# Running the first expert's first slot before the routing of all tokens is known

**Trace summary.** The page is one execution under the profiler, slowest core; times in us unless marked ns, Lnnn a source line. Parts: engine busy times, 40 slices in busy tenths (PEclk is TensorE's granted clock), DMA queues, the critical chain, the costliest instruction groups (busy, mean ns, idle before and its releaser), DMA issues.

```text
span 746.6 us, 15179 instructions
## 1 busy us (share of the span) xinstructions
PE 712.5 (95%) x5120; PEld 647.8 (87%) x5121; DVE 325.9 (44%) x641; ACT 297.8 (40%) x720; POOL 119.2 (16%) x189
## 2 busy tenths in 40 slices
PE   5999999999999999999999985999999999999994
PEld 5899999899999989999999984888888888888883
DVE  3578455412145525441211296735356553652110
ACT  3577445422045435442202351335346444642211
POOL 5111011200011111120000001122222222222111
PEclk9999999999999999999999995999999999999997
DMA  9595121310012322107000062536265744411110
GB/s 303 183 327 185 44 79 52 106 50 1 29 36 79 97 88 59 41 23 268 1 15 29 1 204 93 193 108 223 85 221 192 235 160 150 154 33 42 34 40 28
DMA packets 48061, 80.11 MB, mean 107 GB/s; under 512 B 5325, under 2 KB 29901, under 8 KB 48016
## 3 DMA queue, kind: packets, MB, share of 16 engines
q1 hardware_dynamic: 42976, 64.01, 26.4%
q0 software_dynamic: 5040, 15.47, 6.1%
HBM read 70.03 MB, written 10.49 MB: 108 GB/s over the span
## 4 chain that ended last, share of the span: by engine, by line
PE 92%; DVE 3%; ACT 1%; DMA 1%; issue 1%; POOL 0%; POOLq 0%; ACTq 0%; DVEq 0%
PE bank L437 27%; PE bank L439 26%; PE bank L438 25%; PE bank L511 3%; PE bank L489 3%; PE bank L610 2%; PE bank L501 2%; PE bank L590 1%; DMA xs<-x_rows,gid 1%; DVE wbuf L913 1%; PE bank L449 1%; PE bank L582 1%; DMA w3r<-in_w3T 0%; PE bank L475 0%; PE bank L471 0%
## 5 line engine op out<-in xcount | busy, mean ns | idle before, releaser
L437 PE MATMUL bank<-Wh,abh 128*128 128x272 f32 (+1 forms) x288 | 84.0, 291 | 0.0
L439 PE MATMUL bank<-Wh,abl 128*128 128x272 f32 (+1 forms) x288 | 82.0, 285 | 0.0
L438 PE MATMUL bank<-Wl,abh 128*128 128x272 f32 (+1 forms) x288 | 81.8, 284 | 0.0
L913 DVE TENSOR_TENSOR wbuf<-raw,wbuf 128x1024 f32 (+1 forms) x64 | 75.4, 1221 | 11.9 <-ACT wbuf L727 11.8
L662 ACT ACTIVATE prob<-prob,nmx 128x128 f32<-128x128 f32 x144 | 56.3, 392 | 60.6 <-DVE nmx L832 60.6
L437 PE MATMUL bank<-wbuf,xsTh 128*128 (+1 forms) x176 | 71.8, 408 | 2.3 <-DVE xsTl L1020 2.3
L1153 POOL TENSOR_TENSOR prob<-prob,rec 128x384 f32<-128x384 f32 x48 | 39.7, 828 | 211.9 <-DVE rec L842 208.2
L1065 DVE TENSOR_TENSOR hTl<-bank,hTh 128x512 fp32r<-128x512 f32 x44 | 28.3, 686 | 97.9 <-ACT hTh L775 97.9
L437 PE MATMUL bank<-wbuf,hTh 128*128 x176 | 70.7, 402 | 0.0
L439 PE MATMUL bank<-wbuf,xsTl 128*128 (+1 forms) x176 | 69.9, 397 | 0.0
L438 PE MATMUL bank<-wbuf,xsTh 128*128 (+1 forms) x176 | 69.5, 395 | 0.0
(11 more groups left out here) (178 smaller groups left out, 1491.8 us busy)
## 6 DMA issues: line engine op xcount, KB each, us to landing
raw<-in_expert_w SPq DMA_DIRECT2D x64, 512.0 KB, 4.5
qT<-in_qT SPq DMA_DIRECT2D x24, 192.0 KB, 2.9
kT<-in_kT SPq DMA_DIRECT2D x24, 192.0 KB, 3.3
x_rows<-x_sb POOLq DMA_DIRECT2D x18, 256.0 KB, 2.3
w3r<-in_w3T SPq DMA_DIRECT2D x8, 512.0 KB, 4.1
wo<-in_w_out SPq DMA_DIRECT2D x8, 256.0 KB, 6.5
woT<-in_w_outT SPq DMA_DIRECT2D x4, 512.0 KB, 6.9
vA<-in_v SPq DMA_DIRECT2D x16, 128.0 KB, 2.2
```

The costliest lines, as they stand in the source:

```text
L437: pe.matmul(dst, lh, rh, start=first, stop=False)
L438: pe.matmul(dst, lh, rl, start=False, stop=False)
L439: return pe.matmul(dst, ll, rh, start=False, stop=last)
L913: dve.tensor_tensor(wbuf[:, bass.ds(wcol(e, part, 1, c * PC), PC)], raw[part * NP1 + c][:, :], f32(wbuf[:, bass.ds(wcol(e, part, 0, c * PC ...
```

**Old kernel.**

- measured, median of 3: 749.32 us
- profiled execution: 748.33 us, span 746.6 us
- TensorE busy (matmul): 712.5 us, 95%
- VectorE busy: 325.9 us, 44%
- ScalarE busy: 297.8 us, 40%
- GpSimd busy: 119.2 us, 16%
- mean granted TensorE clock: 0.983 of full

**Reference program.**

```python
attn_out = _attn_ref(**attn_kwargs)        # (4, 8, 576, 64), causal window of 64
x = attn_out.transpose(0, 2, 1, 3).reshape(B * S, H * D)
x = ((x @ w1) * (x @ w2) @ w3) @ w_out     # 2304 x 512
logits = x @ w_gate                        # 8 experts
e_idx = np.argmax(logits, axis=1)
gate_w = softmax(logits)[np.arange(N), e_idx]
eom = 1.0 / (1.0 + np.exp(-(x @ w_output_gate)))
for e in range(8):
    mask = e_idx == e
    h = np.maximum(x[mask] @ w1[e], 0.0)   # 512 -> 1024
    out[mask] = gate_w[mask, None] * eom[mask, e, None] * (h @ w2[e])
```

**Modification.** In chunk 4 (of 0 to 5) VectorE finds the tokens of expert 0 among the 12 token tiles of chunks 0 to 3, and TensorE turns their ranks into the ids of the first 128 of them. GpSimd gathers these rows in the last chunk, TensorE transposes them after the last hidden tile into bank 7, and ScalarE and VectorE split them ahead of the expert's weights. The first slot's first product follows the last row tile, with the matmuls for all slots' ids after its 15th matmul; its second product follows, with the transposes of slot 1 and the matmuls of the scales in its middle; the slot loop starts at 1. If the first 12 tiles have fewer than 128 tokens of expert 0, the missing ones are counted as phantom tokens, so that later ones go to later slots, and expert 0 has at least two slots. Expert 0's weights are loaded once the early ids are there, not once attention is done.

```diff
-    NSLOT = (N + E * (P - 1)) // P
+    ECH = NSUP * NCH - 2
+    ET = ECH * CT
+    NSLOT = (N + E * (P - 1)) // P + 1
...
-            with eng.Fori(0, NSLOT - 2) as s:
+            with eng.Fori(1, NSLOT - 2) as s:
...
-            sp.wait_ge(o_done, UNITS * NGRP)
+            sp.wait_ge(early_ok, 1)
...
# TensorE, chunk()
+                    if cc == ECH and f == 1:
+                        early_ranks()
+                    if cc == ECH and f == 4:
+                        early_ids()
+                if final:
+                    x_transposes(0, bank[7])
...
+            def early_ids():
+                pe.wait_ge(early, EARLY_R + ET)
+                for t in range(ET):
+                    mm = pe.matmul(bank[6][:, 0:2], R0[t][:, :], tok0[:, 2 * t:2 * t + 2], start=(t == 0), stop=(t == ET - 1))
+                mm.then_inc(early_id, 1)
...
-            pe.wait_ge(idx_ok, 1)
-            x_transposes(0)
-            hidden(0, 0)
-
-            pe.wait_ge(rt, RT_SCALES)
-            for t in range(NT):
-                mm = pe.matmul(bank[7][:, 0:2 * NSLOT], R[t][:, :], scales[:, t * 2 * NSLOT:(t + 1) * 2 * NSLOT],
-                               start=(t == 0), stop=(t == NT - 1))
-            mm.then_inc(rt_Ru, 1)
-            x_transposes(1)
+            def second_rows():
+                x_transposes(1)
+                slot_scales()
+
+            for_chunks(chunk)
+
+            pe.wait_ge(xB_ok, NT + 1)
+            hidden(0, 0, slot_ids)
+            pe.wait_ge(xA_ok, NT + 1)
+            h_transposes(0)
+            project(0, 0, 0, second_rows)
+            hidden(1, 0)
+            x_transposes(2)
             pe.wait_ge(tab_ok, 1)
             for_slots(pe, body)
...
# ScalarE, after the chunks
-            for c in range(NP1):
+            for c in range(NP1 // 2):
                 split_hi(1, 0, c)
-            act.wait_ge(idx_ok, 1)
-            xs_out(0)
             relu(0)
+            for c in range(NP1 // 2, NP1):
+                split_hi(1, 0, c)
+            hT_out(0)
             xs_out(1)
+            act.wait_ge(scale_ok, 1)
+            y_scaled(0)
+            relu(1)
+            xs_out(2)
             act.wait_ge(tab_ok, 1)
-            act.wait_ge(scale_ok, 1)
+            for c in range(NP1):
+                split_hi(1, 1, c)
             for_slots(act, body)
...
# VectorE, chunk 4: 9 small operations, 12 tiles R0, 3 small operations
+            def early_places():
+                dve.wait_ge(early_rank, 1)
+                then_early(dve.tensor_copy(tot0[:, :], bank[5][:, 0:ET]))
...
+                for t in range(ET):
+                    dve.tensor_scalar(R0[t][:, :], riota[:, :], pos0[:, t:t + 1], float(OOB), ALU.subtract, ALU.is_equal).then_inc(early, 1)
...
# VectorE, routing and first slots
+            then(dve.tensor_tensor(totE[:, ET - 1:ET], totE[:, ET - 1:ET], n_short[:, :], ALU.subtract))
...
-            then(dve.tensor_scalar(tiles1[:, :], tiles[:, :], 1.0, float(P), ALU.max, ALU.mult))
+            then(dve.scalar_tensor_tensor(tiles1[:, :], tiles[:, :], float(P), least[:, :], ALU.mult, ALU.max))
...
             for p in range(2 * CT, 2 * NP1):
                 split_lo(0, p // NP1, p % NP1)
-            xs_out(0)
+            relu(0)
+            hT_out(0)
...
-            relu(0)
-            dve.wait_ge(rt_Ru, 2)
...
-            for p in range(NP1):
-                split_lo(1, 0, p)
+            for p in range(NP1 - 1):
+                split_lo(1, 0, p)
+            relu(1)
+            xs_out(2)
+            split_lo(1, 0, NP1 - 1)
+            for p in range(NP1):
+                split_lo(1, 1, p)
...
# GpSimd, chunk()
+                if final:
+                    pool.wait_ge(early_ok, 1)
+                    gather(gid0[:, :], ET * P)
...
-            gather(gid[:, 0:1])
```

**Predicted.** TensorE was taken to set the end around the change. Of 13.7 us lost some 4 return as waits, and early matmuls' 1.7 is given back; the stated sum is 749.3 - 9.5 = 739.8 us, 8 in 10 between 736.0 and 744.0.

**Effect.** Change in run time: -1.3%.

The kernel after takes 739.68 us (median of 4 runs, 738.55 to 740.34) against 749.35 us before; the ratio is 0.9871, with a 95% interval of 0.9854 to 0.9888. That is 9.7 us less; 739.8 us was predicted.

A forecast was written before the change was run, and what follows sets the result against it.

The forecast's parts named there:

- What was lost before: Last row tile to end of first slot's second product: 38.7 us, about 25 of work, 13.7 lost to waits and clock.
- What comes back as shorter waits: First slot's start: some 4 of the 13.7 us return through VectorE's late ReLU half, late scales and pushed routing.
- The third part: Before the routing: splitting the early rows ahead of the weight splits pushes the routing by about 1 us.
- The early selection: about 1.7 us for 14 matmuls: Chunk before the last: the 14 early matmuls cost perhaps 1.7 us, which the ids' matmuls give back.
- The later slots unchanged: Slots after the first ones: the prediction's sum has no term for any change in their time.
- The other side: First expert under 128 tokens in four chunks, phantoms add a slot: 12.3 us, about 752; called unlikely, slower overall 0.05.
- 1.5 from the ids' matmuls: Matmuls for all slots' ids: no longer paced by R tiles, they give back the early matmuls' cost, perhaps 1.7 us.

**Why the prediction was right.**

**The main cause** of the 9.7 us gained is that TensorE no longer waits for the first slot's rows before it can begin the experts. Before, the product of the first slot began 15.06 us after the last row tile; now it begins 0.12 us after it. With the early selection and the new order kept, but the gather, the transposes and the split of these rows put back behind the ids of all slots, the kernel took 752.11 us, with a wait of 6.8 us for the rows; with the rows early and the ids' matmuls ahead of the product it took 743.13 us; with the product ahead of them, as in the change, 739.68 us. So rows that are ready early are worth 9.0 us, and running the product over VectorE's routing another 3.4 us. The early selection and the new order without these two made the kernel 3.3 us slower than the kernel before. The clock is the smaller part, and it comes back only with the second step: with the rows early and the ids' matmuls first, 13 of the product's 24 matmuls still ran at 1.2 GHz and the product took 8.3 us by itself in place of 5.6.

**What was lost before: 13.7 us, of which 6.7 for the rows, 1.7 and 2.3 for the R tiles and the split, the rest by the clock.** Right. The terms that the prediction lists as work add up to 25.2 us, for which it says about 25. All three waits of the first slot are gone from the trace after, the granted clock is 1.00 where it was 0.50, and the R tiles no longer pace the ids' matmuls, which take 2.1 us for 3.8. The kernel before with its idle time filled by matmuls of no use kept the clock at 1.00 and did the transposes and the product in 7.7 for 10.7 us: 2.9 us, where the rest had been 3.0. The Trainium skill, "TensorE: Matmul & The Clock Gate", Part 1, says that the array stands at 1.2 GHz by default and that activity releases it to 2.4 GHz; the traces agree, since the matmuls that kept it at 1.00 were useless in everything but that.

**What comes back as shorter waits: 4 us.** Nearly right in size, 3.5 us measured, and two of its three parts as named. The sizes that it named add up to 3.5 as well. VectorE's half of the ReLU was said to be 1.5 us late and was awaited for 1.6; the scales were said to be 1 us late and were awaited for 0.7. The third part, the routing pushed back by 1 us through the split of the early rows, failed: the R tiles begin 1.73 us after the last row tile's last matmul (450.26 to 451.99), before it was 1.50 (445.62 to 447.12), so 0.2 us, about the one VectorE operation that the change adds to the chain. The split of the rows found room: the routing starts 8.2 us ahead of the last row tile's last matmul in both kernels (437.40 to 445.62 before, 442.04 to 450.26 after). In its place stand two waits of 0.6 us that were not named: for the low parts of slot 2's rows ahead of its first product, and for those of slot 1's transposed hidden rows ahead of its second. That the sum of the waits came out is therefore partly luck.

**The early selection: about 1.7 us for 14 matmuls.** Right. The chunk that has it took 1.8 us longer, from x copy to x copy (345.32 to 398.00 for 342.98 to 393.85); the last chunk, which takes the transposes of the early rows, 0.5 us.

```profile
353.46 0.29 PE L592 MATMUL bank<-oh,upper 128*128 128x12 f32 x2
353.60 0.37 PE L593 MATMUL bank<-oh,ones 128*128 128x12 f32 x2
366.39 1.39 PE L598 MATMUL bank<-tok,R 128*128 128x2 f32 x12
```

**The later slots unchanged.** This step was taken for granted, and it failed by 1.2 us: from slot 1's output to the end the kernel after takes 248.4 us, the kernel before 249.6. It stays in the kernel with the first slot's rows gathered late, 248.4 us too, so it does not come from the rows. Term by term, the two traces have 11.5 us less up to slot 1's output, where the prediction's terms make 11.2 (13.7 less 4, and 1.5 from the ids' matmuls), 2.2 us more ahead of it, where it had 1.7, and these 1.2 us less at the end, where it had nothing: 10.5 us in all, of which the medians show 9.7. That the forecast is within 0.1 us of the median, 739.8 for 739.68, is luck; the steps agree to about a microsecond.

**The other side: a slot more through phantom rows, 12.3 us, about 752 us, unlikely.** Right in its price and right not to have come. With only the first token tile searched, so that 121 of the first slot's rows were phantoms and 23 slots ran for 22, the kernel took 751.83 us. The first four chunks have 154 tokens of expert 0, and 128 are enough.

**What to carry to other kernels.**

Where a stage needs the result of a global decision, ask which of its first pieces is fixed already: here the first 128 tokens of expert 0 are known two chunks before the routing of all, and 2.2 us of extra work bought 11.5 us. Look at what the first piece waited for one by one, since the same idle time hid three things, the DMA, the tables of VectorE and the clock, and the early rows alone leave the other two. Put the next global step inside the early piece's work at the place where its inputs will be ready, and count the new order's own waits: here it costs 3.2 us when it has nothing to hide.

**What the runs showed of the hardware that was not expected.**

The length of a slot in the loop differs between two kernels whose loop bodies do the same work. Two outputs of ScalarE, 18 slots apart, in the kernel after (12.24 us a slot), and two, 17 apart, in the kernel before (12.29 us a slot):

```profile
490.11 0.69 ACT L812 ACTIVATE y_sb<-bank,ssc 128x512 f32<-128x512 f32 x1 [5.87 <-PE bank L452]
...
710.43 0.69 ACT L812 ACTIVATE y_sb<-bank,ssc 128x512 f32<-128x512 f32 x1 [4.96 <-PE bank L452]
```

```profile
509.31 0.69 ACT L780 ACTIVATE y_sb<-bank,ssc 128x512 f32<-128x512 f32 x1 [3.09 <-PE bank L439]
...
718.29 0.69 ACT L780 ACTIVATE y_sb<-bank,ssc 128x512 f32<-128x512 f32 x1 [4.99 <-PE bank L439]
```

TensorE waits for nobody between these outputs in either, and the clock is at 1.00. In the trace it is the spacing of the matmuls: a slot's first product of 24 takes 5.54 us (588.53 to 594.07) after and 5.58 us (595.86 to 601.44) before, its second 5.56 and 5.58, because the first matmuls are spaced 0.23 us for longer before they settle at 0.227. Over 18 slots that is 1.0 us. All kernels built on the one after had the short spacing, the filled one built on the kernel before had the long one; what in the program sets it was not tried. The Trainium skill, "TensorE: Matmul & The Clock Gate", "Wait — 56ns, not 53.3ns?", states 426.7 ns from start to start at 1.2 GHz for 512 columns and 215.7 ns at 2.4 GHz. The first agrees with the rows of the kernel with the early rows and the ids' matmuls ahead of the product (456.02 to 456.45, and so on: 0.427); the second is below what any product here shows, 0.227 us, and the measured figure is the one to use.

```profile
456.02 0.63 PE L452 MATMUL bank<-wbuf,xsTl 128*128 128x512 f32 x1
456.45 0.63 PE L450 MATMUL bank<-wbuf,xsTh 128*128 128x512 f32 x1
```

The clock did not fall in the idle time but in the narrow matmuls behind it. With the early rows and the ids' matmuls ahead of the product the granted clock was 1.00 from 453 to 454 us and 0.50 from 454 to 455, so it fell behind 1.9 us of idle time and 2.5 us of the 18 narrow matmuls (from 451.50 on). In the kernel before it was 0.91 from 448 to 449 us and 0.50 from 449 to 450, so it fell behind 1.7 us of idle time and some 1.3 us of them (from 447.56 on). In the kernel after, idle times of 1.6, 0.7, 0.6 and 0.6 us between products left it at 1.00.
